# Two-layer feed-forward behind a gated scan: the odd 448 columns as a first tile of 192 and a last tile of 256, and one transfer for the coefficients

### What does this kernel compute?

```python
sig = 1.0 / (1.0 + np.exp(-f_logit))
f = lower_bound + (1.0 - lower_bound) * sig
for t in range(S):                       # S = 6080
    h = f[:, t] * h + (1.0 - f[:, t]) * x[:, t]
    y[:, t] = h
# layer 1
h = y @ w_in1                            # 256 -> 2048
P = a[0] + a[1] * h + a[2] * h**2 + a[3] * h**3
Q = 1.0 + np.abs(b[0]) * np.abs(h) + np.abs(b[1]) * h**2
x = (P / (Q + 1e-06)) @ w_out1           # 2048 -> 256
# layer 2
r = np.maximum(x @ w_in2, 0.0)
out = (r * r) @ w_out2
```

### Which lines change?

The tiles have the widths 192, eleven times 512, and 256 (13 tiles in place of 12). The host lays out the two coefficient vectors and the bounds as one array of 128 x 8, which one transfer brings in where four did. Two weight pieces that need no free place in the ring are loaded ahead of the gate and input of tile 1, not behind them. Everything else follows from the widths.

```diff
+FIRST, LAST_TILE = 192, 256
...
-    TILES = -(-S // TOK)
-    HEAD = S - (TILES - 1) * TOK
+    widths = [FIRST, *[TOK] * ((S - FIRST - LAST_TILE) // TOK), LAST_TILE]
+    starts = [sum(widths[:t]) for t in range(len(widths))]
+    TILES = len(widths)
...
-        def width(t):
-            return HEAD if t == 0 else TOK
...
         def cols_of(t, dram):
-            start = 0 if t == 0 else HEAD + (t - 1) * TOK
-            return dram[:, :, start:start + width(t)]
+            return dram[:, :, starts[t]:starts[t] + widths[t]]
...
             load_f(0, 0)
             load_f(0, 1)
-            for i, (src, n) in enumerate(((a, 4), (b, 2))):
-                sp.dma_start(coef[:, 4 * i:4 * i + n], src.rearrange("(o n) -> o n", o=1).broadcast_to([P, n])).then_inc(coef_in, 16)
-            for k in range(KD):
-                sp.dma_start(lb[:, k:k + 1], lower_bound[k * P:(k + 1) * P].rearrange("(p o) -> p o", o=1)).then_inc(coef_in, 16)
+            sp.dma_start(coef[:, 0:8], coefs).then_inc(coef_in, 16)
             load_x(0)
-            for c in range(2, RING):
+            for c in (*range(2, RING), IN_RING, IN_RING + 1):
                 load_piece(sp, c)
             for k in range(KD):
                 load_f(1, k)
             load_x(1)
-            for c in (IN_RING, IN_RING + 1, *range(RING, IN_RING)):
+            for c in range(RING, IN_RING):
                 load_piece(sp, c)
...
                 if i == 0:
-                    dve.wait_ge(coef_in, 16 * (2 + KD))
+                    dve.wait_ge(coef_in, 16)
...
+    bounds = inputs["lower_bound"].reshape(-1, P).T
+    rows = [np.broadcast_to(inputs[k], (P, len(inputs[k]))) for k in ("moe_a", "moe_b")]
+    inputs = dict(inputs, coefs=np.concatenate([*rows, bounds], axis=1))
```

More of the change, by code:

```diff
@@ L19, with build @@
 LAG_RELU = LAG_UP2 + 1
-def build(nc, x, f_logit, lower_bound, w_in1, w_out1, a, b, w_in2, w_out2, out):
+def build(nc, x, f_logit, coefs, w_in1, w_out1, w_in2, w_out2, out):
     D, S = x.shape
@@ L35, in build @@
     RING = 5
-    assert KD == 2 and STEPS == 8 and HEAD % 4 == 0 and FC * D == KD * FF
+    assert KD == 2 and STEPS == 8 and sum(widths) == S and FC * D == KD * FF
     x_cols, f_cols, out_cols = (z.rearrange("(k p) s -> p k s", p=P) for z in (x, f_logit, out))
@@ L106, in need @@
                 eng.wait_ge(semaphore, count)
-        def width(t):
-            return HEAD if t == 0 else TOK
         def wide(n):
-            return width(n // STEPS)
+            return widths[n // STEPS]
         def cols_of(t, dram):
-            start = 0 if t == 0 else HEAD + (t - 1) * TOK
-            return dram[:, :, start:start + width(t)]
+            return dram[:, :, starts[t]:starts[t] + widths[t]]
         def layer1(n):
@@ L171, in load_f @@
                 need(sp, scanned, KD * (t - 1) + k + 1)
-                sp.dma_start(gate_sb[:, k, 0:width(t)], cols_of(t, f_cols)[:, k, :]).then_inc(f_loaded[k], 16)
+                sp.dma_start(gate_sb[:, k, 0:widths[t]], cols_of(t, f_cols)[:, k, :]).then_inc(f_loaded[k], 16)
             def load_x(t):
@@ L177, in load_x @@
                     sp.wait_ge(carried, t + 1)
-                sp.dma_start(hid_sb[:, :, 0:width(t)], cols_of(t, x_cols)).then_inc(x_loaded, 16)
+                sp.dma_start(hid_sb[:, :, 0:widths[t]], cols_of(t, x_cols)).then_inc(x_loaded, 16)
             load_f(0, 0)
             load_f(0, 1)
-            for i, (src, n) in enumerate(((a, 4), (b, 2))):
-                sp.dma_start(coef[:, 4 * i:4 * i + n], src.rearrange("(o n) -> o n", o=1).broadcast_to([P, n])).then_inc(coef_in, 16)
-            for k in range(KD):
-                sp.dma_start(lb[:, k:k + 1], lower_bound[k * P:(k + 1) * P].rearrange("(p o) -> p o", o=1)).then_inc(coef_in, 16)
+            sp.dma_start(coef[:, 0:8], coefs).then_inc(coef_in, 16)
             load_x(0)
-            for c in range(2, RING):
+            for c in (*range(2, RING), IN_RING, IN_RING + 1):
                 load_piece(sp, c)
@@ L200, in _ @@
                     sp.wait_ge(y_ready, t - 1)
-                    sp.dma_start(cols_of(t - 2, out_cols), y_sb[:, :, 0:width(t - 2)]).then_inc(y_stored, 16)
+                    sp.dma_start(cols_of(t - 2, out_cols), y_sb[:, :, 0:widths[t - 2]]).then_inc(y_stored, 16)
                 if s == 6 and t + 2 < TILES:
@@ L239, in up1 @@
                 need(pe, num_done, n - 1 if n <= STEPS else n)
-                up(h1_of(n), win[0], x1, s, width(t)).then_inc(up1_done, 1)
+                up(h1_of(n), win[0], x1, s, widths[t]).then_inc(up1_done, 1)
             def down1(n):
@@ L247, in down1 @@
                 pe.wait_ge(g1lo_done, n + 1)
-                down(y1, wout[0], g1, s, n % 2, width(t)).then_inc(down1_done, 1)
+                down(y1, wout[0], g1, s, n % 2, widths[t]).then_inc(down1_done, 1)
             def up2(m):
@@ L257, in up2 @@
                 need(pe, relu_done, m)
-                up(h2, win[1], x2, s, width(t)).then_inc(up2_done, 1)
+                up(h2, win[1], x2, s, widths[t]).then_inc(up2_done, 1)
             def down2(m):
@@ L265, in down2 @@
                 g2_wait(pe, m)
-                down(y2, wout[1], g2, s, m % 2, width(t)).then_inc(down2_done, 1)
+                down(y2, wout[1], g2, s, m % 2, widths[t]).then_inc(down2_done, 1)
             for n in range(GROUPS + LAG_DOWN2):
@@ L280, in exp_gate @@
                 act.wait_ge(f_loaded[k], 16 * (t + 1))
-                g = gate_sb[:, k, 0:width(t)]
+                g = gate_sb[:, k, 0:widths[t]]
                 act.activation(g, g, ACT.Exp, scale=-1.0).then_inc(gate_exp, 1)
@@ L293, in x1_round @@
                 act.wait_ge(up1_done, t * STEPS)
-                act.activation(x1[0][:, :, 0:width(t)], hid_sb[:, :, 0:width(t)], ACT.Copy).then_inc(x1hi_ready, 1)
+                act.activation(x1[0][:, :, 0:widths[t]], hid_sb[:, :, 0:widths[t]], ACT.Copy).then_inc(x1hi_ready, 1)
             def x2_round(t):
@@ L300, in x2_round @@
                     act.wait_ge(w_lo, IN_RING)
-                act.activation(x2[0][:, :, 0:width(t)], y1[:, :, 0:width(t)], ACT.Copy).then_inc(x2hi_ready, 1)
+                act.activation(x2[0][:, :, 0:widths[t]], y1[:, :, 0:widths[t]], ACT.Copy).then_inc(x2hi_ready, 1)
             def y_copy(t):
@@ L307, in y_copy @@
                     act.wait_ge(w_lo, len(pieces))
-                act.activation(y_sb[:, :, 0:width(t)], y2[:, :, 0:width(t)], ACT.Copy).then_inc(y_ready, 1)
+                act.activation(y_sb[:, :, 0:widths[t]], y2[:, :, 0:widths[t]], ACT.Copy).then_inc(y_ready, 1)
             def round_piece(c):
@@ L352, in _ @@
                 act.wait_ge(scanned, k + 1)
-                act.activation(x1[0][:, k, 0:HEAD], hid_sb[:, k, 0:HEAD], ACT.Copy).then_inc(x1hi_first[k], 1)
+                act.activation(x1[0][:, k, 0:FIRST], hid_sb[:, k, 0:FIRST], ACT.Copy).then_inc(x1hi_first[k], 1)
             for n in range(GROUPS + LAG_DOWN2 + STEPS):
@@ L384, in reciprocal_part @@
             def reciprocal_part(t, i):
-                half = width(t) // 2
+                half = widths[t] // 2
                 dve.wait_ge(gate_plus1, KD * t + i // 2 + 1)
@@ L390, in scan @@
             def scan(t, k):
-                hid, f = hid_sb[:, k, 0:width(t)], gate_sb[:, k, 0:width(t)]
+                hid, f = hid_sb[:, k, 0:widths[t]], gate_sb[:, k, 0:widths[t]]
                 dve.wait_ge(gate_ready, KD * t + k + 1)
@@ L401, in keep_state @@
                 dve.wait_ge(scanned, KD * (t + 1))
-                nc.vector.tensor_copy(carry.rearrange("p (k o) -> p k o", o=1), hid_sb[:, :, width(t) - 1:width(t)]).then_inc(carried, 1)
+                nc.vector.tensor_copy(carry.rearrange("p (k o) -> p k o", o=1), hid_sb[:, :, widths[t] - 1:widths[t]]).then_inc(carried, 1)
             def x1_rest(t):
-                hid, hi, lo = (z[:, :, 0:width(t)] for z in (hid_sb, x1[0], x1[1]))
+                hid, hi, lo = (z[:, :, 0:widths[t]] for z in (hid_sb, x1[0], x1[1]))
                 dve.wait_ge(x1hi_ready, t)
@@ L409, in x2_rest @@
             def x2_rest(t):
-                y, hi, lo = (z[:, :, 0:width(t)] for z in (y1, x2[0], x2[1]))
+                y, hi, lo = (z[:, :, 0:widths[t]] for z in (y1, x2[0], x2[1]))
                 dve.wait_ge(x2hi_ready, t + 1)
@@ L457, in _ @@
                 dve.wait_ge(x1hi_first[k], 1)
-                last = nc.vector.tensor_tensor(x1[1][:, k, 0:HEAD], hid_sb[:, k, 0:HEAD], x1[0][:, k, 0:HEAD].bitcast(F32), ALU.subtract)
+                last = nc.vector.tensor_tensor(x1[1][:, k, 0:FIRST], hid_sb[:, k, 0:FIRST], x1[0][:, k, 0:FIRST].bitcast(F32), ALU.subtract)
             last.then_inc(x1lo_ready, 1)
@@ L502, in _ @@
                     lo_piece(EARLY + n)
-INPUTS = ("x", "f_logit", "lower_bound", "moe_w_in", "moe_w_out", "moe_a", "moe_b", "moe2_w_in", "moe2_w_out")
+INPUTS = ("x", "f_logit", "coefs", "moe_w_in", "moe_w_out", "moe2_w_in", "moe2_w_out")
 def kernel(**inputs):
```

### What does the profiler show before the change?

One profiled execution on the slowest core, in us unless ns is written; L12 is line 12 of the kernel. 1 busy time (PEld: TensorE's weight loads), 2 busy tenths in 40 slices (PEclk: granted clock), 3 DMA queues, 4 the chain that ended last, 5 costly groups with the idle time before them and its releaser, 6 DMA issues.

```text
span 1161.2 us, 12060 instructions
## 1 busy us (share of the span) xinstructions
PE 1069.3 (92%) x4608; PEld 881.6 (76%) x4608; DVE 1001.3 (86%) x820; ACT 887.5 (76%) x894; POOL 243.6 (21%) x105
## 2 busy tenths in 40 slices
PE   2556788999999999999999999999999999999897
PEld 1445576888888888888888888888888888888676
DVE  4999899889989989989989989989989989887421
ACT  4665686888878878878878878878878878778454
POOL 2222241212212212212122122122122122122000
PEclk9777899999999999999999999999999999999899
DMA  6002100000000000000000000000000000000000
GB/s 220 29 2 71 55 19 19 19 17 19 19 19 19 19 19 19 19 19 19 19 19 19 19 19 19 19 19 19 19 19 19 19 19 1 1 19 1 0 19 19
DMA packets 17017, 27.84 MB, mean 24 GB/s; under 512 B 1600, under 2 KB 6464, under 8 KB 16960
## 3 DMA queue, kind: packets, MB, share of 16 engines
q1 hardware_dynamic: 16416, 26.03, 7.1%
q10 hardware_dynamic: 544, 1.05, 0.3%
HBM read 20.84 MB, written 6.23 MB: 23 GB/s over the span
## 4 chain that ended last, share of the span: by engine, by line
PE 69%; DVE 20%; issue 6%; ACT 4%; DMA 1%; SPq 0%; DVEq 0%; ACTq 0%
PE y L213 35%; PE h L213 34%; DVE g_hi L430 3%; DVE q_sb L432 3%; DVE p_sb L422 3%; DVE p_sb L434 2%; DVE lin_sb L419 2%; DVE g_lo L436 2%; DVE gate_sb L388 2%; ACT relu_sb L320 1%; ACT relu_sb L324 1%; ACT q_sb L332 1%; DVE x_lo L412 1%; DMA coef<-lower_bound_dram 1%; DVE hid_sb L394 0%
## 5 line engine op out<-in xcount | busy, mean ns | idle before, releaser
L500 POOL TENSOR_TENSOR g_lo<-relu_sb,g_hi 128x1024 fp32r<-128x1024 f32 (+1 forms) x85 | 204.0, 2401 | 720.5 <-ACT q_sb L332 720.5
L213 PE MATMUL y<-g_hi,wout_hi 128*128 128x512 f32 (+1 forms) x768 | 306.6, 399 | 51.5 <-DVE g_lo L436 37.0
L213 PE MATMUL h<-x_hi,win_hi 128*128 128x512 f32 (+1 forms) x768 | 301.8, 393 | 35.9 <-DVE x_lo L458 20.6
L213 PE MATMUL y<-g_lo,wout_hi 128*128 128x512 f32 (+1 forms) x768 | 303.9, 396 | 0.0
L213 PE MATMUL y<-g_hi,wout_lo 128*128 128x512 f32 (+1 forms) x768 | 303.6, 395 | 0.0
L213 PE MATMUL h<-x_lo,win_hi 128*128 128x512 f32 (+1 forms) x768 | 300.8, 392 | 0.0
L213 PE MATMUL h<-x_hi,win_lo 128*128 128x512 f32 (+1 forms) x768 | 300.2, 391 | 0.0
L320 ACT ACTIVATE relu_sb<-h 128x1024 f32<-128x1024 f32 (+1 forms) x96 | 97.9, 1020 | 189.9 <-PE h L213 183.5
L213 PEld LDWEIGHTS y<-g_hi,wout_hi 128*128 128x128 f32 x768 | 148.1, 193 | 90.1 <-issue 36.2
L213 PEld LDWEIGHTS h<-x_hi,win_hi 128*128 128x128 f32 x768 | 146.8, 191 | 67.7 <-issue 23.9
L419 DVE TENSOR_TENSOR lin_sb<-lin_sb,h 128x1024 f32<-128x1024 f32 (+1 forms) x96 | 115.7, 1205 | 79.1 <-ACT q_sb L332 79.0
(11 more groups left out here) (42 smaller groups left out, 939.2 us busy)
## 6 DMA issues: line engine op xcount, KB each, us to landing
gate_sb<-f_logit_dram SPq DMA_DIRECT2D x22, 256.0 KB, 2.6
hid_sb<-x_dram SPq DMA_DIRECT2D x11, 512.0 KB, 3.7
out_dram<-y_sb SPq DMA_DIRECT2D x11, 512.0 KB, 2.8
wraw<-moe_w_out_dram SPq DMA_DIRECT2D x4, 512.0 KB, 7.9
wlate<-moe_w_in_dram SPq DMA_DIRECT2D x3, 512.0 KB, 5.7
y_sb<-moe_w_out_dram SPq DMA_DIRECT2D x3, 512.0 KB, 3.9
wraw<-moe_w_in_dram ACTq DMA_DIRECT2D x2, 512.0 KB, 5.9
wraw<-moe_w_in_dram SPq DMA_DIRECT2D x2, 512.0 KB, 7.9
```

The lines of the kernel that those rows point to most:

```text
L213: last = nc.tensor.matmul(dst, w[wi], m[mi], start=start and i == 0, stop=stop and i == 2)
L500: nc.gpsimd.tensor_tensor(lo, act2, hi.bitcast(F32), ALU.subtract).then_inc(g2lo_done, 1)
```

### How long did it take before?

| | |
|---|---|
| time, median of 3 runs | 1163.2 us (1161.42 to 1163.75) |
| profiled execution | 1163.0 us, span 1161.2 us |
| TensorE (matmul) busy | 1069.3 us, 92%, 4608 matmuls |
| VectorE busy | 1001.3 us, 86% |
| ScalarE busy | 887.5 us, 76% |
| GpSimd busy | 243.6 us, 21% |
| mean granted TensorE clock | 0.972 |

### Did it help?

Slower: a run takes 0.54% more time than it did.

The changed kernel is slower, by half a per cent. It takes 1169.49 us (median of 5 runs, 1168.54 to 1170.65) against 1163.2 us; the ratio is 1.0054 with a 95% interval of 1.0039 to 1.0068. The forecast was 1157 us.

The account below looks back on a forecast made before the run. The prediction took TensorE to set the pace in the middle and VectorE to bound the first tile. It summed 1163.2 - 8 (start) - 29 (first tile) - 5 (next tile) + 67 (last tile) - 31 (drain) = 1157 us, range 1147 to 1169.

Parts of the forecast that it names:

- The price of the last tile, 67 us: Last tile: eight new groups, each 24 matmuls of 512 and 24 of 256 columns, 8 x (5.44 + 2.9) = 67 us added.
- The rival step: 256-column matmuls held by 0.19 us weight loads: 20 to 25 us added, about 1180 us; slower given 0.18.
- The first tile, 29 us from shorter VectorE operations: First tile: seven VectorE operations by eight groups, 512 fewer elements each, save 30 us; some lost to weight waits, 29 gained.
- The start, 8 us earlier by one transfer and narrower work: Start: one transfer and gate, scan and split over 192 columns bring the first matmul from 20.56 to 12.5 us.
- Tile 1, 5 us gained: Tile after the first: GpSimd's narrower residuals get less in VectorE's way, 5 us gained.
- The drain, 31 us: Drain behind the last tile: narrower layer-2 groups (20 us) and halved waits (11 us), 31 us gained.
- 20 us for narrower matmuls: Drain: eight layer-2 groups shrink from 5.44 to 2.9 us, 20 us gained.
- 11 us for waits that halve: Drain: its waits on ScalarE and VectorE for whole groups halve, 11 us gained.

### Why was the prediction wrong?

The forecast was 1157 us; the kernel took 1169.5 us against 1163.2 before.

**Main cause of the outcome.** The 256 columns taken out of the first tile need a thirteenth tile, eight more steps in which TensorE has hardly a pause (65.85 us busy of 67.0). Each holds 24 matmuls of 512 and 24 of 256 columns and takes 2 x 4.18 us; measured, this tile adds 67.4 us. What comes back is 4.4 us at the start, 27.6 us in the first tile, 26.8 us in the drain and 1.2 us in the tiles between: 60.0 us, so the span grows by 7.4 us. Three further runs bear this out. With 448 columns last and 12 tiles, so an end narrower by 64 columns without a further tile, the kernel was as fast as before or a little faster (ratio 0.9985, 0.9972 to 0.9998). With the 256-column tile second, so 13 tiles and a full-width end, it took 1185 us against 1161.3. With the old widths and only the new loads it took 0.9977 of the time before.

The price of this tile was forecast rightly. What failed in the forecast is the size of what comes back: 73 us were counted and 60 came, short by 3.6 us at the start, 1.4 in the first tile, 5.1 in tile 1 and 4.2 in the drain, while the tiles between gave 1.3 that the forecast had put at nothing.

**Step by step.**

- *The price of the last tile, 67 us: right.* It rested on a weight load following another after 0.11 us, so that a 256-column matmul should take 0.12 us. Twelve took 1.44 us, 120 ns each. The rival step, that a weight load, recorded as 0.19 us long, holds each narrow matmul, is refuted for 256 columns by the same number: the loads overlap. Below that width it holds in part: the 192-column matmuls of the first tile came 0.11 us apart at the full clock, hardly faster than those of 256 columns and the same as the loads' own spacing. The Trainium skill, page "TensorE: Matmul & The Clock Gate", section "LDWEIGHTS (loading the stationary operand)", gives a load's time in ns as its columns divided by 1.2, which makes 107 ns for 128 columns, an estimate; the trace's spacing of 0.11 us agrees.

- *The first tile, 29 us from shorter VectorE operations: nearly right.* 27.6 us came. The 1.04 ns an element of VectorE held (606 ns for 384 elements).

- *The start, 8 us earlier by one transfer and narrower work: only 4.4 came.* The coefficients landed at 7.70 us in place of 9.68. The step that failed is what I put behind it: gate and scan were scaled with the columns, but two weight rests of GpSimd lay beside them. A GpSimd operation of 2.4 us held the VectorE operation next to it for 2 us, however few columns that had: a scan of 192 columns took 2.58 us beside it and 0.62 us with the rest moved away, and the first matmul then started at 14.22 us instead of 16.16. The multiply ahead of it was held in the same way by the other rest (1.93 us, where the next one took 0.33); without that too the first matmul would stand near 12.6 us, an estimate, close to the 12.5 forecast. The Trainium skill says on the page "SBUF — State Buffer", section "Who interferes with whom", that a VectorE instruction with two SBUF inputs contends with a GpSimd instruction that reads SBUF, and calls the pair of ports that they share an exclusive lock. The trace agrees: multiply and scan, with two inputs, were stretched to 1.93 and 2.58 us. VectorE's reciprocals, with one input, took 1.97 us for three although GpSimd's operation began within them.

- *Tile 1, 5 us gained because GpSimd's narrower operations get less in VectorE's way: none came.* Two things were wrong. First, that term was too large. GpSimd was busy for 4.0 us less in tile 1 (22.3 against 26.3) and VectorE for 3.6 us less (88.6 against 92.2), but some 2.6 us of VectorE's 3.6 are the five operations left over from the first tile, 512 elements shorter each; that leaves about 1 us for GpSimd (an estimate at 1.04 ns an element). Second, VectorE then waited 3.7 us more.

- *Tile 1, the waits that the forecast left out.* The step left out is that in the first steps of a wide tile behind a narrow one TensorE is exposed. The first group of tile 1 can't start until its input is split, at 70.7 us; its 12 matmuls took 5.50 us at a granted clock of 0.50, and the next group's 5.12. Behind them come ScalarE's two operations of 1.2 and 1.1 us, while VectorE has only four operations on 384 elements to do, 4.5 us with the stretched one. It idled for 3.25 us before it could start on that group and 1.48 us before the next. Filling TensorE's pauses with spare matmuls brought the clock to 1.00 from 70 to 90 us and these two groups to 3.05 and 3.07 us, and tile 1 from 96.6 to 92.1 us. That this is about the 5 us forecast is luck, since the forecast had them from another cause. In the kernel before tile 1 took 96.5 us, and 97.5 with the same filling. Its first group ran in 3.0 us without it; its third took 4.45 us, 3.00 with the filling, and VectorE, which had operations of 896 and 1024 elements to do, did not wait for it in either. With the old widths and the new loads the first group took 4.6 us at a clock of 0.64, and VectorE idled 0.35 us before it. Why the clock was low at the first group in one kernel and full in the other stays open: TensorE was busy for 63% of the first tile in the changed kernel and 59% in the kernel before. As a remedy the filling is worth nothing here: the kernel with it took 1168.35 us against 1161.3 of the kernel before beside it, since the added matmuls cost 2.8 us in tile 0 and 2.3 us ahead of the drain.

- *The drain, 31 us: 26.8 came.* Of 20 us for narrower matmuls 17.7 came, because one of the sixteen stretches still belongs to the 512-column tile ahead. Of 11 us for waits that halve 9.1 came: 5.9 us at the very end (13.4 to 7.5), only 0.9 us at the split between the layers, where ScalarE still works on a 512-column group, and 2.3 us at the first 24 matmuls, which ran at the lower clock behind a pause in both kernels (8.18 to 5.89 us). The clock is not what is missing here: at full pace these 24 would take 5.44 and 4.18 us, so the low clock cost 2.7 us before and 1.7 after. With TensorE kept busy they took 4.15 us.

- *The sum.* The three gains at the start, in tile 1 and in the drain were taken 3.6 to 5.1 us too high, mostly on the same assumption: that time shrinks with the columns. Where a neighbour's fixed operation, a clock level or the wider tile next door sets the time, it doesn't. The forecast's balance was 67 us against 73; the 13.4 us by which its terms were off together turned a gain of 6 us into a longer span of 7.4.

- *What stays open.* The new loads alone gave 0.23% (0.10 to 0.36), 2.0 us by the medians, of which the start shows 1.1 us in the profiled runs; where the rest lies wasn't found.

### What carries over to other kernels?

Before moving columns from a stage where one engine idles to a new tile elsewhere, write down both sides: the new tile's steps come at the full pace of the busiest engine (here 8.4 us a step, eight steps), and the fill and drain give back less than the columns suggest. Shortening a pipeline's first tile lays open the first group of the next, wider one, so look at what the other engines still have to do while that group runs, and at the clock TensorE has there. When scaling an operation by its columns, check first whether something beside it, of fixed length, stretches it.

### What did the runs show of the hardware?

- A GpSimd operation of 2.4 us on 1024 elements took up to 2 us out of one VectorE operation with two inputs beside it, about as much from a small one as from a large one: 0.62 to 2.58 us for a scan of 192 columns, 0.63 to 2.61 for an operation on 384 elements, 1.09 to 3.14 for one of 896.
- Pauses of TensorE that look harmless because VectorE sets the pace can leave it at the lower clock when it is needed: 12 matmuls of 512 columns took 5.50 us at a granted clock of 0.50, and 3.05 us when the pauses were filled (1.00). They need not: in the kernel before, with much the same pauses, the same group took 3.0 us.
- Matmuls of 512 columns follow each other after 227 ns and those of 256 after 120 ns, each with its own weight load; the load's record of 0.19 us isn't its price. Those of 192 columns follow each other after 0.11 us at the full clock, so narrowing from 256 to 192 columns saved TensorE next to nothing.
